# Later weight preparations and loads, and a first softmax read straight from PSUM in halves

## The edit

It does three things. In `plan`, the loads of k and p, q and v for the batch after next move to later slots of each round (2 to 9, 9 to 12, 6 to 19), and the loads, preparations and stores of w2_in are placed by one table of slots counted from the start of round 0: pair 0 is loaded at slot 25, prepared in slots 29 to 34 and stored at 35 (before: loaded at 1, prepared in 15 to 23, stored at 24), pair 1 at 35, 39 to 47 and 48 (before: 25, 37 to 47 and 47); from the third pair on, load, preparation and store stay in the slots they had. The cuts of x in the last round move by a few slots. And in batch 0 alone, the softmax over keys takes its maximum and its exp from the PSUM banks, in halves, without the ScalarE copies to SBUF: the maxima and sums of the halves are put together by small VectorE operations.

```diff
@@ PREP, stage
+PREP = ((25, (29, 29, 30, 31, 32, 33, 34), 35), (35, (39, 39, 40, 42, 43, 45, 47), 48), (49, (53, 53, 54, 55, 61, 61, 63), 64))
...
-            "scores1": (("s1_kept", 2 * k + 1), ("s1_kept", 2 * k + 2)),
+            "scores1": (("s1_kept", 2 * k - 3), ("s1_kept", 2 * k - 2)) if x else (("exp0", g + 1), ("exp0", g + 3)),
@@ plan
-                at[2].append(("load_pk", x + 1))
-                at[6].append(("load_v", x + 1))
-                at[9].append(("load_q", x + 1))
+                at[9].append(("load_pk", x + 1))
+                at[12].append(("load_q", x + 1))
+                at[19].append(("load_v", x + 1))
...
-            for k, slot in enumerate((10, 12, 14, 16, 18, 20, 22)):
+            for k, slot in enumerate((12, 14, 15, 16, 20, 22, 23)):
                 at[slot - 1].append(("cut_x_hi", 0, k))
...
-        at[1].append(("load_w2", r))
-        for k, slot in enumerate(((15, 15, 16, 18, 20, 22, 23), (13, 13, 14, 15, 19, 21, 23))[r] if r < 2 else (5, 5, 6, 7, 13, 13, 15)):
-            at[slot].append(("prep", r, k))
-        if r == 1:
-            at[0].append(("store_w2", 0))
-        if r:
-            at[23 if r == 1 else 16].append(("store_w2", r))
+        for i in range(NPAIR):
+            load, passes, store = PREP[min(i, 2)]
+            late = 0 if i < 2 else (i - 2) * SLOTS
+            if (load + late) // SLOTS == r:
+                at[load % SLOTS].append(("load_w2", i))
+            for k, slot in enumerate(passes):
+                if (slot + late) // SLOTS == r:
+                    at[slot % SLOTS].append(("prep", i, k))
+            if (store + late) // SLOTS == r:
+                at[store % SLOTS].append(("store_w2", i))
@@ scalar
-                if name == "scores1":
+                if name == "scores1" and args[0]:
...
+                elif name == "exp1" and args[0] == 0:
+                    _, par = args
+                    q.wait_ge("max0", 4 * par + 4)
+                    for h, total_of in enumerate((2, 7)):
+                        e.activation(w1[par][:, h * HALF:(h + 1) * HALF], bank[(scored_in[h] + par) % NBANK][:, 0:HALF], ACT.Exp,
+                                     bias=stat1[par][:, 1:2], scale=SCALE, accum_out=stat1[par][:, total_of:total_of + 1]
+                                     ).then_inc(sems["exp0"], 1)
@@ vector
+                if name == "soft1" and args[0] == 0:
+                    _, par = args
+                    st = stat1[par]
+                    for h in range(2):
+                        q.wait_ge("s1", h + 1)
+                        e.tensor_reduce(st[:, 5 + h:6 + h], bank[(scored_in[h] + par) % NBANK][:, 0:HALF], AX.X, ALU.max
+                                        ).then_inc(sems["max0"], 1)
+                    q.wait_ge("max0", 4 * par + 2)
+                    e.tensor_reduce(st[:, 0:1], st[:, 5:7], AX.X, ALU.max).then_inc(sems["max0"], 1)
+                    q.wait_ge("max0", 4 * par + 3)
+                    e.tensor_scalar(st[:, 1:2], st[:, 0:1], -SCALE, None, ALU.mult).then_inc(sems["max0"], 1)
...
+                        q.wait_ge("exp0", 2 * par + 2)
+                        e.scalar_tensor_tensor(st[:, 3:4], st[:, 2:3], EPS, st[:, 7:8], ALU.add, ALU.add
+                                               ).then_inc(sems["recip1"], 1)
```

More of the change, by code:

```diff
@@ L358, in ramp @@
             self.unit(q, k)
-SEMS = ("s1 s1_kept max1 exp1 recip1 turned1 w_kept pack packed pack_T pp_ready s2 s2_kept back max2 centered2 exp2 "
+SEMS = ("s1 s1_kept max0 max1 exp0 exp1 recip1 turned1 w_kept pack packed pack_T pp_ready s2 s2_kept back max2 centered2 exp2 "
         "recip2 a_ready turned2 at_kept built g_hi g_lo a_hi a_lo gate_val tanh silu y_ready "
@@ L461, in program @@
             tiles.append(x)
+        scored_in = [j for name, *_, j in order.steps if name == "scores1"][:2]
         turned_in = [j for name, *_, j in order.steps if name == "turn2"]
@@ L591, in tensor @@
                     x, par = args
-                    q.wait_ge("exp1", 2 * x + par + 1)
+                    if x:
+                        q.wait_ge("exp1", 2 * x + par - 1)
+                    else:
+                        q.wait_ge("exp0", 2 * par + 2)
                     for part, tiles in enumerate(((0, P, 2 * P, 3 * P), (OVER,))):
@@ L759, in scalar @@
                                      ).then_inc(sems["s1_kept"], 1)
+                elif name == "exp1" and args[0] == 0:
[5 more added lines that the diff above has]
+                                     ).then_inc(sems["exp0"], 1)
                 elif name == "exp1":
                     x, par = args
-                    q.wait_ge("max1", 2 * (2 * x + par) + 2)
+                    q.wait_ge("max1", 2 * (2 * (x - 1) + par) + 2)
                     e.activation(w1[par][:, :], w1[par][:, :], ACT.Exp, bias=stat1[par][:, 1:2], scale=SCALE,
@@ L914, in vector @@
             for name, *args, j in order.steps:
-                if name == "soft1":
+                if name == "soft1" and args[0] == 0:
[9 more added lines that the diff above has]
+                    e.tensor_scalar(st[:, 1:2], st[:, 0:1], -SCALE, None, ALU.mult).then_inc(sems["max0"], 1)
+                elif name == "soft1":
                     x, par = args
-                    k, st = 2 * x + par, stat1[par]
-                    q.wait_ge("s1_kept", 4 * x + 3 + par)
+                    k, st = 2 * (x - 1) + par, stat1[par]
+                    q.wait_ge("s1_kept", 4 * x - 1 + par)
                     e.tensor_reduce(st[:, 0:1], w1[par][:, :], AX.X, ALU.max).then_inc(sems["max1"], 1)
@@ L924, in vector @@
                     k, st = 2 * x + par, stat1[par]
-                    q.wait_ge("exp1", k + 1)
-                    e.tensor_scalar(st[:, 3:4], st[:, 2:3], EPS, None, ALU.add).then_inc(sems["recip1"], 1)
+                    if x:
+                        q.wait_ge("exp1", k - 1)
+                        e.tensor_scalar(st[:, 3:4], st[:, 2:3], EPS, None, ALU.add).then_inc(sems["recip1"], 1)
+                    else:
+                        q.wait_ge("exp0", 2 * par + 2)
+                        e.scalar_tensor_tensor(st[:, 3:4], st[:, 2:3], EPS, st[:, 7:8], ALU.add, ALU.add
+                                               ).then_inc(sems["recip1"], 1)
                     q.wait_ge("recip1", 2 * k + 1)
```

## The program it belongs to

```python
# B, H, S, D = 8, 8, 576, 64; 32 packed rows per head; x has 4608 rows of 512
def sm_attn(qq, kk, vv):
    s = scale * np.matmul(qq, kk.transpose(0, 1, 3, 2))
    s = s - np.max(s, axis=-1, keepdims=True)
    a = np.exp(s)
    a = a / (np.sum(a, axis=-1, keepdims=True) + 1e-09)
    return np.matmul(a, vv)
p_packed = sm_attn(p, k, v)
x = sm_attn(q, p_packed, p_packed)             # then laid out as (B * S, H * D)

g = x @ w_gate                                 # w_gate, w_val: 512 x 1536
x = (g / (1 + np.exp(-g)) * (x @ w_val)) @ w_out

h = x @ w_in                                   # 512 x 2048
g = np.where(h >= 1, h, np.where(h <= -1, 0.0, (h + 1) ** 2 / 4))
out = g @ w_out2
```

## The kernel as it stood

| what | value |
|---|---|
| median of three runs | 1492.63 us |
| the profiled execution's own time | 1492.82 us |
| its span | 1490.8 us |
| TensorE matmul (PE) busy | 1464.1 us, 98% |
| TensorE weight load (PEld) busy | 1310.5 us, 88% |
| VectorE (DVE) busy | 849.3 us, 57% |
| ScalarE (ACT) busy | 783.1 us, 53% |
| GpSimd (POOL) busy | 782.3 us, 52% |
| chain that ended last, share of PE | 94% |

### One profiled run, no edit

The page is one execution under the profiler, slowest core; times in us unless marked ns, Lnnn a source line. Parts: engine busy times, 40 slices in busy tenths (PEclk is TensorE's granted clock), DMA queues, the critical chain, the costliest instruction groups (busy, mean ns, idle before and its releaser), DMA issues.

```text
span 1490.8 us, 26411 instructions
## 1 busy us (share of the span) xinstructions
PE 1464.1 (98%) x10232; PEld 1310.5 (88%) x10232; DVE 849.3 (57%) x1593; ACT 783.1 (53%) x1608; POOL 782.3 (52%) x836
## 2 busy tenths in 40 slices
PE   5998999999999999999999999999999999999999
PEld 3887898989889898998988989888898889898887
DVE  3897787869788786988633433342352343334222
ACT  3654545454545545445455654564565465556544
POOL 2686766667566666767544434344343343343342
PEclk9999999999999999999999999999999999999999
DMA  9968989798888977796563453354346336335341
GB/s 307 344 208 314 317 272 324 259 308 274 283 271 267 310 257 240 247 320 218 168 232 123 139 184 127 121 184 139 109 134 198 100 104 228 99 124 166 99 140 52
DMA packets 162764, 309.75 MB, mean 208 GB/s; under 512 B 14160, under 2 KB 102224, under 8 KB 162640
## 3 DMA queue, kind: packets, MB, share of 16 engines
q0 software_dynamic: 48240, 163.34, 33.9%
q1 hardware_dynamic: 114400, 144.72, 28.8%
HBM read 263.45 MB, written 44.56 MB: 207 GB/s over the span
## 4 chain that ended last, share of the span: by engine, by line
PE 94%; DVE 3%; ACT 1%; issue 1%; POOL 1%; DMA 1%; SPq 0%; DVEq 0%; POOLq 0%; ACTq 0%
PE bank L573 87%; PE bank L657 3%; DVE yl_raw L993 1%; PE bank L624 1%; PE bank L607 1%; PE bank L587 1%; PE bank L634 1%; PE bank L645 1%; PE bank L596 1%; DMA k_in<-kT 0%; DVE xl L1053 0%; DVE g_lo L973 0%; DVE x L1012 0%; DVE yl_raw L979 0%; DVE yl_raw L983 0%
## 5 line engine op out<-in xcount | busy, mean ns | idle before, releaser
L1189 POOL TENSOR_TENSOR g3l<-g3l_raw,g3h 128x384 fp32r<-128x384 f32 x192 | 198.7, 1035 | 431.0 <-ACT g3h L893 430.6
L1064 DVE TENSOR_TENSOR total<-bank,kept 128x384 f32<-128x384 f32 x192 | 107.0, 557 | 469.2 <-PE bank L573 243.5
L1144 POOL TENSOR_TENSOR yl<-yl_raw,yh 128x576 fp32r<-128x576 f32 x168 | 242.8, 1446 | 132.5 <-ACT yh L835 131.7
L573 PE MATMUL bank<-yh,wy 128*128 128x288 f32 x1344 | 304.5, 302 | 4.7 <-issue 2.4
L573 PEld LDWEIGHTS bank<-yh,wy 128*128 128x128 f32 x1344 | 224.5, 188 | 31.9 <-issue 29.3
L573 PE MATMUL bank<-a_hi,g_hi 128*128 128x288 f32 x768 | 230.1, 300 | 3.3 <-DVE a_lo L1037 1.6
L573 PE MATMUL bank<-wo3h,g3l 128*128 128x512 f32 x576 | 227.8, 396 | 0.0
L573 PE MATMUL bank<-xh,wi_lo 128*128 128x384 f32 x672 | 227.3, 338 | 0.0
L573 PE MATMUL bank<-xh,wi_hi 128*128 128x384 f32 x672 | 227.3, 338 | 0.0
L573 PE MATMUL bank<-wo3h,g3h 128*128 128x512 f32 x576 | 226.9, 394 | 0.0
L573 PE MATMUL bank<-xl,wi_hi 128*128 128x384 f32 x672 | 226.9, 338 | 0.0
(11 more groups left out here) (98 smaller groups left out, 2618.3 us busy)
## 6 DMA issues: line engine op xcount, KB each, us to landing
wy<-wy_scratch POOLq DMA_DIRECT2D x147, 512.0 KB, 4.9
w_raw<-w_gate SPq DMA_DIRECT2D x48, 512.0 KB, 4.8
w_raw<-w_val SPq DMA_DIRECT2D x48, 512.0 KB, 6.1
wi_hi<-w_scratch POOLq DMA_DIRECT2D x47, 512.0 KB, 4.0
wi_lo<-w_scratch POOLq DMA_DIRECT2D x47, 512.0 KB, 4.7
wi_hi<-w_scratch POOLq DMA_DIRECT2D x47, 384.0 KB, 5.4
wi_lo<-w_scratch POOLq DMA_DIRECT2D x47, 384.0 KB, 6.0
wy_scratch<-wy SPq DMA_DIRECT2D x21, 512.0 KB, 8.6
```

Source lines behind the costliest of these rows:

```text
L573: done = e.matmul(out, a, b, start=first and c == 0, stop=last and c == n - 1, skip_group_check=again)
L1064: e.tensor_tensor(total[t % 2][:, :], sums[k != 1][:, 0:TT], kept[(0, 2, 1, 3)[k]][:, :], ALU.add).then_inc(sems["sum"], 1)
L1144: e.tensor_tensor(yl[c][:, :, :], y[c][:, :, :], yh[c][:, :, :].bitcast(F32), ALU.subtract).then_inc(sems["yl"], 1)
L1189: e.tensor_tensor(gl[t % GR][:, :], ramp_raw[t % GR][:, :], gh[t % GR][:, :].bitcast(F32), ALU.subtract).then_inc(sems["gl"], 1)
```

## A guess before measuring

The prediction took TensorE to bound the kernel, so only its idle time could be won. Gains of 3.5 us (gated stage), 0.4 us (cuts of x) and 0.3 us (head) sum to 4.2 us: 1488.5 us, range 1485.5 to 1491.5.

## On the chip

Change in run time: -0.2%.

The changed kernel takes 1490.2 us (median of 17 runs, 1488.69 to 1490.95), the kernel before, run beside it, 1493.16 us (17 runs, 1491.33 to 1494.92). The ratio is 0.998, 95% interval 0.9973 to 0.9987: about 3.0 us faster, 1.9 to 4.0 us by the interval.

A forecast was written before the change was run, and what follows sets the result against it.

The forecast's parts named there:

- the two likeliest cases: Whole kernel time: faster by over 0.2%, chance 0.60, and within 0.2%, chance 0.36.
- A DMA arriving late: Gated stage, 140 to 180 us: TensorE's 2.35 us idle is a late w_out reload; part of about 3.5 us back.
- Taking the first w2_in preparation out of the slots where GpSimd is crowded: Gated stage, slots 15 to 23 to 29 to 34: relieves GpSimd, TensorE waits 1.6 us; part of about 3.5 us back.
- The moved cuts of x in the last round: Between 680 and 700 us: may win back 0.4 us of TensorE's 1.23 us idle time.
- The softmax in halves: Head: reading PSUM directly starts the exp 0.6 us earlier, two half exps cost 0.3 us, about 0.3 us stays.
- The feared other side: Gated stage: squeezed preparation delays GpSimd's low halves of y and reloads, about 8 us waits, 1496 us; slower chance 0.04.

## Looking back

### Why the prediction was right, and where its steps were not

**The time.** Forecast were 1488.5 us and a gain of a little over 4 us; measured were 1490.2 us and about 3.0 us (ratio 0.998, 0.9973 to 0.9987). Direction and range held, and the middle of the forecast was too fast. The gain lies on the border between the two likeliest cases, over 0.2% faster and within 0.2%, so it does not decide between them.

**The main cause.** The gain is the schedule's, and the softmax in halves takes part of it back. With the schedule alone, the softmax as before, the kernel took 1488.2 us against 1492.69, and the whole change beside it 1490.3; with the softmax alone 1493.6 against 1492.78. Most of the schedule's gain is one gap of 2.35 us on TensorE near 147 us, closed. That gap stood behind a wait of GpSimd of 11.16 us for the DRAM store of a w_out tile. The store was issued 8.2 us after its tile was ready, as the queue was still issuing the loads of w2_in, p and k, and took 9.6 us to land, with those loads of p and k still under way. GpSimd did nothing else during the wait, so the low half of y came late, and TensorE waited for it. With only the k and p, q and v loads moved, GpSimd's wait was 6.9 us, the gap was gone and the kernel 2.6 us faster. With only the load, preparation and store of the first two w2_in pairs moved, the wait was 3.4 us, the gap gone and the kernel 3.4 us faster.

**"A DMA arriving late", at the point of the first reload.** The right stretch and size (2.35 us, all came back), but one link was wrong. TensorE did not wait for the reload: it went on at 148.87 us, right after the low half of y was cut at 148.8 us and only 2 us after the reload was issued, while such reloads take 6.9 us in the median between 100 and 185 us. The late DMA was a store, and it acted through GpSimd. By the Trainium skill, page "DMA: Bandwidth & Descriptors", section "Queues, rings and completion order", each DMA engine goes round the queues that have work for it, a packet at a time, and takes the descriptors of one ring in order. The trace agrees with the order: the load of k issued at 136.07 us landed at about 145 us, and the store issued behind it, at 137.25 us, at 146.8 us. The turns between queues no trace here shows. With the loads later, the w_out stores of the changed kernel landed in a median of 5.0 us between 100 and 185 us, against 9.0 us before. The transfers taken out of the start of this round are 4.1 MB by the sizes in the profile (1.8 the store, 1.15 each of k and v), not some 3 MB.

**Taking the first w2_in preparation out of the slots where GpSimd is crowded.** The forecast of 3.5 us, less the 2.35 us of the gap, leaves about 1.2 us for this, out of 1.6 us in which TensorE waited for GpSimd's halves of w_out. In TensorE's idle time from 100 to 140 us it brought 0.75 us: one of the two waits of 0.8 us went, the other stayed. By the starts of the products it brought 1.0 us at that place. With only the w2_in pairs moved, the lead grew by 1.1 us up to slot 25; with only the loads moved, by none. So this term was near, and at most 0.4 us too large. The room for the preparation was read a little wrong: of the 16 us in which GpSimd is not busy between 140 and 180 us, 6.8 us were the wait for the store itself, which went.

**The moved cuts of x in the last round.** Forecast were 0.4 us of 1.23 us; nothing came, the idle time from 680 to 700 us is 1.23 us in both. It is two waits of TensorE for VectorE, of 0.64 and 0.59 us, and both stand in the kernel before, in the changed one and in the one with only the w2_in pairs moved, whose cuts of x did not move. The first ends right behind a cut on VectorE that takes 4.19 us where most others take 0.95. That cut stands at slot 12 in both schedules, while GpSimd subtracts for the low halves of w2_in. The step failed because it gave a gain to moved work without asking whether the one slow operation moved. The Trainium skill, page "SBUF — State Buffer", section "Terms", says that VectorE and GpSimd contend for one pair of SBUF ports, which is locked for the whole instruction so that the loser is blocked. That fits a stretched VectorE cut while GpSimd's subtractions run, but no run here took it apart.

**The softmax in halves.** Forecast was a gain of 0.3 us, from an exp that starts 0.6 us earlier and takes 0.3 us longer. On its own chain that was right: counted from the second half of the scores the exp started 0.54 us earlier, and the first transposes came after 3.32 us against 3.65. In the timed runs it is no gain: alone its ratio was 1.0005 (0.9996 to 1.0014), and the whole change is 2.1 us slower in the median than the schedule alone. The step that failed is the view that the head is all that this part of the change touches. All three traces with the softmax in halves lose 0.4 us behind a pause on VectorE near 350 us and 0.9 us at the last stores of the output (3.1 us instead of 2.2 for the store that ScalarE waits for there), and none of the five with the old softmax does. Less the 0.3 us gained that is a loss of 1.0 us, near the 0.8 us by which the softmax alone was slower. Why either place is slower stays open. The rest of the 2.1 us, about 1.1 us, is not settled. In the two profiles it is in the head: the first gated product of the whole change started at 30.59 us, 0.9 us behind that of the schedule alone, in spite of the shorter softmax. In another execution of the same code it started at 28.88 us, so this may be scatter; whether it is in the timed runs, no run shows.

**The feared other side**, GpSimd made late by the squeezed preparation: it did not come. From 140 to 180 us GpSimd rose from 23.77 to 29.62 us busy and TensorE did not idle at all. But the danger is real where a store comes in: with the store of the first pair alone put nine slots later, just ahead of the next preparation, GpSimd waited 7.84 us for it, TensorE idled 4.32 us, and the kernel took 1496.45 us, 3.7 us slower.

**The sum.** Forecast were 3.5 us from the gaps, 0.4 us from the cuts of x and 0.3 us from the softmax, 4.2 us. The traces show 3.1 us of gaps, nothing from the cuts, and 0.3 us gained and 1.3 us lost with the softmax. That is 2.1 us, and the rest of the measured 3.0 us is not accounted for; it is of the size by which the head scatters, and the interval goes down to 1.9 us. That the time came out within 2 us of the forecast is therefore in part luck: the loss with the softmax was not foreseen. The 3.9 us between the two profiled spans have in them a lead of 1.76 us at slot 0, most of which is such scatter.

### What to carry to other kernels

When an engine that cuts operands also issues reloads behind stores, look for its own waits on DMA before counting its busy time: one blocked wait of 11 us cost TensorE 2.4 us although GpSimd was busy for only 52% of the span. Moving a transfer is only half a change; ask what next overwrites its buffer, as one store put later made the kernel 3.7 us slower while the same store moved together with its successor made it faster. Time each part of a change alone: here one part took back about half of what the other brought, 2.1 of 4.5 us, and the whole still came out faster. Work with the median of many runs when a head of low TensorE activity is involved, as two profiles of one code differ there by 1.7 us.

### What the runs showed of the hardware that was not expected

- TensorE in the head: the same 32 small products took 1.21 us in some executions and 2.17 us in others, with PEclk at 1.00 from 17 to 20 us in both profiles of the changed kernel. In every profile the first gated products, after TensorE had mostly waited for the softmax of the queries, ran at the lower level of the clock (PEclk 0.50).
- A gap costs more than itself. After an idle stretch of 4.32 us the granted clock was at the lower level (0.60 from 175 to 180 us, 0.72 from 180 to 185). A gap of 2.2 us brought it down in one profile (0.71) and one of 2.4 us did not in another.
- Issues took longer where the DMA engines were full: the two issues of k took 3.48 us at a DMA share of 1.09, and 1.04 us at the start of the kernel, where the share of the first 4 us is 0.46.
- Four more VectorE instructions in the head went with a pause of 0.46 us on VectorE 340 us later, in the same slot in three traces, and with a store 0.9 us slower at the very end, again in the same three and in none of the other five. Why was not found.
